# VectorE's output multiplications last in each attention step, first Q and K by head, two first decay transfers

### What is the reference?

```python
s_pos = np.maximum(s, 0.0)
cum = np.cumsum(s_pos, axis=-1)
bias = -(cum[:, :, :, None] - cum[:, :, None, :])
scores = scale * np.matmul(q, k.transpose(0, 1, 3, 2))
scores = np.where(causal, -1000000000.0, scores + np.minimum(bias, 0.0))
attn = np.exp(scores - np.max(scores, axis=-1, keepdims=True))
attn = attn / (np.sum(attn, axis=-1, keepdims=True) + 1e-09)
x = np.matmul(attn, v)            # then heads side by side: 2304 x 512
xn = x / rms * rms_g              # rms of a row of x
y = (silu(xn @ w_gate) * (xn @ w_val)) @ w_out
h = y @ w_in
return (h - np.tanh(h)) @ w_out2
```

### What does the change do?

In VectorE's step `output` goes from its place behind `recip` to the end of the step, behind the second head's `minima` and `evacuate`. The first pair's K and Q come by head, in four transfers with a semaphore each, where two held both heads, and the splits of a head wait for that head alone. The high parts of the first pair's two decay rows go in one transfer, and so do the low parts: two transfers for four.

```diff
--- before.py
+++ after.py
@@ -218,6 +218,7 @@
 
         s_in = sem("s_in"); cum_out = sem("cum_out"); gcol_in = sem("gcol_in")
         qk_in = [sem("qk_in0"), sem("qk_in1")]
+        k_head = [sem("k_head0"), sem("k_head1")]; q_head = [sem("q_head0"), sem("q_head1")]
         decay_in = [sem("decay_in0"), sem("decay_in1")]
         qo_in = [sem("qo_in0"), sem("qo_in1")]; qo_first = sem("qo_first")
         k_first = sem("k_first"); klo_first = sem("klo_first"); qlo_first = sem("qlo_first")
@@ -297,13 +298,14 @@
                     sp.wait_ge(o_evac, ALL)
                 sp.dma_start(WR[:, d % 2], w_down[mlp * M1 + k]).then_inc(wr_in[d % 2], 16)
 
-            load_qk(0, 0, 0)
+            for hh in range(2):
+                sp.dma_start(Kraw[:, 0, hh], kT[0, :, hh]).then_inc(k_head[hh], 16)
+                sp.dma_start(Qraw[:, 0, hh], qT[0, :, hh]).then_inc(q_head[hh], 16)
             load_qk(0, 1, 1)
             for row, part in enumerate((cum_hi, cum_lo)):
                 sp.wait_ge(cum_step, 4 + row)
-                for hh in range(2):
-                    sp.dma_start(KD[D + row:D + row + 1, 0, hh].bitcast(F32), part[hh:hh + 1].bitcast(F32)
-                                 ).then_inc(decay_in[0], 16)
+                sp.dma_start(KD[D + row:D + row + 1, 0].bitcast(F32), part[0:2].bitcast(F32)
+                             ).then_inc(decay_in[0], 16)
             sp.dma_start(cum_dram[:, 0], cum_hi.bitcast(F32)).then_inc(cum_out, 16)
             sp.dma_start(cum_dram[:, 1], cum_lo.bitcast(F32)).then_inc(cum_out, 16)
             load_v(0, 0, 0)
@@ -374,7 +376,7 @@
             def prepare(b, p):
 
                 j, k = p % 2, b * PAIRS + p
-                pool.wait_ge(qk_in[j], 2 * 16 * (2 * b + p // 2 + 1))
+                pool.wait_ge(qk_in[j], 2 * 16 * (2 * b + p // 2 + j))
 
                 wait(pool, scores_done, 2 * (b * STEPS + QB * (p - 1)))
                 pool.nop(nofuse=True)
@@ -493,8 +495,8 @@
                         prepare(b + (p + 1) // PAIRS, (p + 1) % PAIRS)
                     extra(b, p)
 
-            pool.wait_ge(qk_in[0], 2 * 16)
             for hh in range(2):
+                pool.wait_ge(q_head[hh], 16)
                 pool.tensor_scalar(QA[:, 0, hh], Qraw[:, 0, hh], 1.0, 1.0, ALU.mult, ALU.mult).then_inc(q_hi, 1)
             pool.memset(onesm[:], 1.0 / DM).then_inc(onesm_set, 1)
             pool.memset(eps[:], RMS_EPS).then_inc(onesm_set, 1)
@@ -593,9 +595,10 @@
                         guess(c)
 
             act.preload_act_table_set("natural_log_exp_and_others")
-            act.wait_ge(qk_in[0], 2 * 16)
             for hh in range(2):
+                act.wait_ge(k_head[hh], 16)
                 act.activation(KA[:, 0, hh], Kraw[:, 0, hh], ACT.Copy).then_inc(k_first, 1)
+                act.wait_ge(q_head[hh], 16)
                 act.activation(QO[0:D, 0, hh], Qraw[0:D, 0, hh], ACT.Copy).then_inc(qo_first, 1)
             for b in range(B):
                 batch(b, first=(b == 0), last=(b == B - 1))
@@ -837,16 +840,15 @@
                     p, u = n // QB, n % QB
                     for hh in range(2):
                         minima(b, n, hh)
-                        if hh == 0:
-                            if n >= 1 or not first:
-                                recip(b, n - 1)
-                            if n >= O_LAG or not first:
-                                output(b, n - O_LAG)
+                        if hh == 0 and (n >= 1 or not first):
+                            recip(b, n - 1)
                         if n >= T_LAG or not first:
                             evacuate(b, n - T_LAG, hh)
                         if hh == 0:
                             for c, _ in root_events((MS_AT + 1,), b, n):
                                 read_mean(c)
+                    if n >= O_LAG or not first:
+                        output(b, n - O_LAG)
                     for c, t in root_events(ADD_AT, b, n):
                         add_square(c, t)
                     for c, i in root_events(NEWTON_AT, b, n):
@@ -1015,7 +1017,7 @@
                 j, k = p % 2, b * PAIRS + p
                 if u == 0:
                     if hh == 0:
-                        pe.wait_ge(decay_in[j], 16 * (2 * b + p // 2 + (4 if j == 0 else 1)))
+                        pe.wait_ge(decay_in[j], 16 * (2 * b + p // 2 + (2 if j == 0 else 1)))
                         wait(pe, qo_in[j], 16 * (2 * b + p // 2 + j))
                     if isinstance(b, int) and k == 0:
                         for ready in (qo_first, klo_first, qlo_first):
```

### What does the profiler show before the change?

How to read it: one execution, slowest core, us unless ns; L and a number is a source line. 1 busy time by engine, 2 the same in 40 slices (tenths; PEclk the granted TensorE clock), 3 DMA queues, 4 the chain that set the end, 5 groups by cost and what they waited for, 6 DMA issues and landing times.

```text
span 1030.2 us, 18062 instructions
## 1 busy us (share of the span) xinstructions
PE 995.2 (97%) x6084; PEld 910.2 (88%) x6084; DVE 750.8 (73%) x1535; ACT 544.3 (53%) x1159; POOL 579.8 (56%) x560
## 2 busy tenths in 40 slices
PE   5998889999999999999999999999999999999998
PEld 4776666778999999999999999999889998899887
DVE  6787888776888768788767667687756877578543
ACT  5677766775554445543544435555444545455432
POOL 7977777982978018883058860299005980069300
PEclk9999999999999999999999999999999999999999
DMA  8344433411212222212122122122213222141122
GB/s 255 111 136 129 140 125 100 137 46 42 82 62 83 62 62 68 76 62 83 42 82 82 63 82 62 62 65 80 72 52 134 71 83 62 43 142 62 52 62 93
DMA packets 48099, 87.75 MB, mean 85 GB/s; under 512 B 5166, under 2 KB 14382, under 8 KB 48010
## 3 DMA queue, kind: packets, MB, share of 16 engines
q1 hardware_dynamic: 48010, 86.60, 26.8%
HBM read 77.28 MB, written 4.87 MB: 80 GB/s over the span
## 4 chain that ended last, share of the span: by engine, by line
PE 88%; DVE 7%; issue 3%; DMA 1%; ACT 0%; DVEq 0%; SPq 0%; POOL 0%; POOLq 0%
PE BK L1094 25%; PE BK L1095 25%; PE BK L1096 25%; PE OP L1063 4%; PE TP L1047 4%; DVE PR L778 3%; PE SC L1032 3%; DVE X L811 2%; PE SC L1033 1%; DVE PT L800 1%; DMA Qraw<-in_qT 1%; DVE RE L786 0%; PE BK L1150 0%; DVE RR L788 0%; DVE SQ L817 0%
## 5 line engine op out<-in xcount | busy, mean ns | idle before, releaser
L1094 PE MATMUL BK<-XC,WU 128*128 128x384 f32 x840 | 281.7, 335 | 0.1
L1096 PE MATMUL BK<-XC,WU 128*128 128x384 f32 x840 | 280.7, 334 | 0.0
L1095 PE MATMUL BK<-XC,WU 128*128 128x384 f32 x840 | 280.6, 334 | 0.0
L403 POOL TENSOR_TENSOR ST<-ST 128x256 f32<-128x256 f32 x60 | 58.7, 978 | 295.6 <-DMA ST<-in_w_up 295.3
L878 DVE TENSOR_TENSOR WU<-ST,WU 128x512 fp32r<-128x512 f32 x177 | 170.4, 967 | 0.3 <-ACT WU L618 0.3
L1094 PEld LDWEIGHTS BK<-XC,WU 128*128 128x128 f32 x840 | 157.7, 188 | 1.3 <-issue 0.7
L1095 PEld LDWEIGHTS BK<-XC,WU 128*128 128x128 f32 x840 | 157.7, 188 | 0.3
L1096 PEld LDWEIGHTS BK<-XC,WU 128*128 128x128 f32 x840 | 157.7, 188 | 0.0
L674 ACT ACTIVATE WD<-WR 128x512 fp32r<-128x512 f32 x84 | 53.0, 631 | 168.8 <-PE BK L1096 168.8
L926 DVE TENSOR_TENSOR WD<-WR,WD 128x512 fp32r<-128x512 f32 x84 | 60.7, 723 | 104.7 <-ACT WD L674 104.6
L618 ACT ACTIVATE WU<-ST 128x512 fp32r<-128x512 f32 x177 | 117.2, 695 | 2.6 <-POOL ST L406 1.8
(11 more groups left out here) (111 smaller groups left out, 1968.1 us busy)
## 6 DMA issues: line engine op xcount, KB each, us to landing
ST<-in_w_up SPq DMA_DIRECT2D x120, 256.0 KB, 2.8
WR<-in_w_down SPq DMA_DIRECT2D x84, 256.0 KB, 2.6
Kraw<-in_kT SPq DMA_DIRECT2D x16, 576.0 KB, 4.3
Qraw<-in_qT SPq DMA_DIRECT2D x16, 576.0 KB, 6.2
out_rows<-HF SPq DMA_DIRECT2D x18, 256.0 KB, 2.1
QO<-QA SPq DMA_DIRECT2D x15, 288.0 KB, 6.7
Vt<-in_v SPq DMA_DIRECT2D x16, 256.0 KB, 2.9
Vt<-in_v SPq DMA_DIRECT2D x16, 32.0 KB, 2.0
```

The source lines that it names most:

```text
L403: pool.tensor_tensor(raw[:, 3], raw[:, 6], raw[:, 5], ALU.add).then_inc(s_done, 1)
L1094: pe.matmul(dst, w(0), x(0), start=start, stop=False, skip_group_check=skip_group_check)
L1095: pe.matmul(dst, w(0), x(1), start=False, stop=False, skip_group_check=skip_group_check)
L1096: return pe.matmul(dst, w(1), x(0), start=False, stop=stop, skip_group_check=skip_group_check)
```

### How long did it take before?

| | |
|---|---|
| median of 3 (lowest, highest) | 1031.56 us (1030.29, 1032.81) |
| profiled execution, its own time | 1031.94 us |
| its span | 1030.2 us |
| granted TensorE clock, mean | 1.0 of full speed |
| TensorE busy (matmul) | 995.2 us, 97% |
| VectorE busy | 750.8 us, 73% |
| ScalarE busy | 544.3 us, 53% |
| GpSimd busy | 579.8 us, 56% |
| TensorE busy from 180 to 220 us (attention) | 37.02 us of 40 |
| TensorE busy from 300 to 400 us (feed-forward) | 100.00 us of 100 |

### Did it help?

New time over old: 0.9893, so faster.

The changed kernel takes 1020.46 us (median of 4, 1019.23 to 1021.96), the kernel before 1031.62 (median of 4, 1030.29 to 1032.81): 0.9893 of the time, 95% interval 0.9874 to 0.9912, or 11.2 us less. The profiled execution took 1021.20 us.

A forecast was written before the change was run, and what follows sets the result against it. It took TensorE as the fullest engine, interrupted by waits in attention. From 1031.6 us it took 6.5 for waits (5.5 + 1.0) and 1.0 for the start, giving 1024.1; it said 1024.5 us, range 1019.5 to 1030.5.

The forecast's parts named there:

- The copy's wait: Attention: TensorE's 7.4 us of waits, 16 in all, for VectorE's copies of transposed probabilities fall by three quarters, 5.5 us.
- waits that the view puts down to nothing it shows: Attention: 5.2 us of TensorE's waits, 16 in all, with no cause shown, fall by a fifth, 1.0 us.
- the earlier second minima: Attention, VectorE: the second head's minima, with the copies, come up to 0.57 us earlier in each step; no separate gain.
- The start: First loads: VectorE goes on about 1.5 us sooner, two decay issues of 0.6 us fall away; only 1.0 us counted.
- nothing on TensorE needs the outputs at once: Attention: the output multiplications can go last, since their product buffer is asked for a step later; no cost given.
- the later freed buffers: Attention: later outputs delay minima, ScalarE's copies and value products by 0.35 us a pair; about 1036 us; slower 0.10.

### Why was the prediction right in kind and too small?

**The main cause.** VectorE's output multiplications, up to 0.57 us a step, stood ahead of the second head's minima and of the PSUM copies for which TensorE's next scores and transposes wait. With them at the end of the step a pair of heads takes 12.85 us for 13.63, and there are 16 pairs. That move alone took the kernel from 1031.54 to 1021.63 us, 9.9 us, where the prediction had 6.5. The loads by head and the two decay transfers alone made no difference clear of noise (ratio 0.9998, 0.9987 to 1.001). The prediction's sum was 1024.1 us; the step from there to 1024.5 has no reason in it.

**The copy's wait.** The prediction took TensorE's 7.4 us of waits for the first head's copy, one wait a pair, and let three quarters go, 5.5 us. With the multiplications moved behind that copy and no further, the wait fell to 0.2 us, the step of the 192-key block went from 3.72 to 3.24 us and the time from 1031.5 to 1024.5, 7.0 us. In the traces 1.1 us of this is an addition on VectorE that took 2.13 us in the kernel before and 0.85 us in this one (last section). That leaves about 5.9 us, an estimate from one trace of each kernel, so this term was about right in size.

**The second head.** Here the prediction was too small. It let a fifth go of 5.2 us of waits that the view puts down to nothing it shows, 1.0 us. It named the earlier second minima but gave their waits, 2.8 us, no term. In fact the rest of the move was worth 2.9 us (1024.5 to 1021.6), net of what it gave back elsewhere (below). The gain is in the step of the 576-key block (2.94 us, then 2.53), and all of it ahead of the second head's scores. Here are the first head's scores, the transposes and the second head's scores in TensorE's timeline, in the kernel before and then in the changed one:

```profile
203.78 0.40 PE L1032 MATMUL SC<-KA,QA 128*128 128x288 f32 x1
...
204.42 0.49 PE L1047 MATMUL TP<-ident,PR 128*128 128x128 f32 x3
205.10 0.37 PE L1032 MATMUL SC<-KA,QA 128*128 128x288 f32 x1 [0.18 <-DVE NM L778]
```

```profile
194.82 0.40 PE L1034 MATMUL SC<-KA,QA 128*128 128x288 f32 x1
...
195.47 0.49 PE L1049 MATMUL TP<-ident,PR 128*128 128x128 f32 x3
195.73 0.37 PE L1034 MATMUL SC<-KA,QA 128*128 128x288 f32 x1
```

From the first head's scores to the second's takes 1.32 us with the wait and 0.91 without it: 0.18 us of idling stood for 0.41 us of time. But the second head's copy has to come early as well. With the multiplications behind the second minima and still ahead of that copy, the same stretch took 0.91 us too, but the next transposes then idled 0.44 us, and a pair took 13.22 us, no better than with the multiplications behind the first copy (13.13).

The waits without a name went from 5.2 to 4.1 us, about as forecast, but they are not the same waits. In the kernel before they are 0.34 us in the step of the 64-key block, behind a copy of VectorE, and in the changed kernel 0.26 us in the step of the 192-key block, behind one of ScalarE. The step that lost its wait did not get shorter (2.68 us for 2.60): a wait of 0.2 us for ScalarE's filling-in of the reciprocals came in its place. Those come to 4.7 us in the changed kernel.

**What idle time does not show.** The prediction counted idle time alone. The waits of TensorE that the view lists for attention fell from 18.8 to 12.8 us, 6.0 us, close to its 6.5. Its busy time over the whole run fell too, by 3.3 us (995.2 to 991.9) with as many matmuls, and over one pair by 0.27 us (12.64 to 12.37, 116 matmuls each). The lines above show how: with no wait, the second scores start 0.23 us before the shown end of the transposes. The busy time held some waiting, and the prediction put that at nothing.

**The start.** The prediction gave it 1.0 us, and no run shows or excludes that. The step did go as told: Q split 1.2 us sooner, first scores at 10.17 and 10.43 us for 10.79 and 11.94. But the lead did not last. In the changed kernel TensorE idled 0.78 us ahead of the second pair, and at that pair's 320-key block it was 0.49 us ahead, where the new order alone was 0.69 ahead. With the new start alone a lead of 1.09 us at that block was lost 115 us later, where TensorE idled and the granted clock fell to 0.63 and 0.50, which it did not do at the same place in the kernel before. Scatter hides what is left: the first score came between 10.06 and 11.56 us in five traces with the new loads and between 10.30 and 10.79 in three with the old. Whether the wait at the second pair is for its Q copy stays open: with that copy issued first the wait was gone, but so it would have been by that execution's late start.

**The gain given back.** The prediction said that nothing on TensorE needs the outputs at once, and named the later freed buffers as the danger. That danger is real, but only at two places: the products for the mean squares wait for the output of the same step. They idled 1.6 us where they had idled 0.2 at most. The stretch around each, from the 576-key block to the next pair's 192-key block, became 0.34 us longer (6.84 to 7.18, the first one) where a plain stretch became 0.31 us shorter (5.54 to 5.23). That is 0.65 us given back at each, or 1.3 us in all. With the outputs early in those two steps alone each stretch took 6.3 us. Elsewhere the output has a step of slack, and TensorE's waits for it come to 0.2 us.

**The clock.** It is part of the scatter and not of the gain: both profiled executions had a mean of 1.00. With the new order alone and the same 1.62 us of idling as in the changed kernel, one execution was granted 0.53 of the clock for the 3.6 us behind it and lost 1.4 us, the other kept 1.00. The Trainium skill, "TensorE: Matmul & The Clock Gate", section "What's actually happening", says that the array runs at 1.2 GHz by default, that activity releases it to 2.4 GHz, and that the moment of the release varies from run to run. These rows agree with the two levels (0.53 and 1.00); what varies in them, behind the same idle time, is the fall.

### What carries over to other kernels?

On an engine that serves several steps at once, put first what another engine waits for, and last what has a step of slack; here up to 0.57 us of work a step, moved by a few places, was worth 0.78 us in every 13.63. Look for what waits for the same step's result ahead of such a move: two such places gave back 1.3 us. Price a wait by the distance between the starts of the instructions on both sides of it, with and without it, and not by its idle time: here 0.18 us idle was 0.41 us of time. A wait that the view can't name is still a wait: find the instruction that ends just before it.

### What was not expected of the hardware?

The first matmuls run slow while the profile gives the clock as 1.00. In the changed kernel four transposes took 1.11 us at 22.79 us and 0.66 us at 90.66 us, both in stretches with a granted clock of 1.00; the time at which they become short differed between the traces, about 24.6 us in the kernel before, 26 us in the changed one and 30 us with the output multiplications behind the first copy, and the second pair's 320-key block came anywhere from 28.17 to 31.37 us. So the recorded clock does not tell these two durations apart in the early stretch; what slows the matmuls there, no run shows.

VectorE's addition of two 128x384 operands in SBUF took 0.56 to 0.66 us in five of its six places in the changed kernel, and 2.13 us at one place in the kernel before, beside a GpSimd subtraction of 1.83 us:

```profile
144.32 1.83 POOL L441 TENSOR_TENSOR XC<-X,XC 128x768 fp32r<-128x768 f32 x1
...
144.44 2.13 DVE L817 TENSOR_TENSOR SQ<-SQ 128x384 f32<-128x384 f32 x1
```

Three more such additions (2.06 to 2.20 us) stand in the traces of the new start alone and of the multiplications ahead of the second copy. Each of the four began 0.03 to 0.18 us behind the subtraction and ended about 0.42 us after it. The Trainium skill, "GPSIMD Engine Reference", section "1. Specifications", says that GpSimd's SBUF interfaces are shared with VectorE, with contention for instructions with two SBUF inputs; the trace agrees, with 2.13 for 0.66 us. In the changed kernel the same addition began 0.33 us ahead of the subtraction (138.83 and 139.16 us), and took 0.66 us. The new order won about 1.5 us of VectorE's time at that one place by chance of timing, and 1.1 us of TensorE's: in the kernel before the stretch around it took 7.98 us, and the like stretch without a slow addition 6.84. That is 1.1 of the 10.5 us by which the changed kernel leads at the end of attention; whether the other executions had it, no trace shows.
